# Mixing work of a spectral transform, placed anew over slots, two PSUM banks and ScalarE's queue

## The diff under test

The 67 mixing steps stand in even slots as before, the last 24 spread a little wider (the last from slot 134 to 138). S1 goes from odd slots to even ones and from bank d0 to d1; S5 goes from offsets 2 and 4 of a tile to 1 and 3 and from d1 to d0. In a TensorE slot S4 comes first after F2's high part, then F2's low part, then S3; before it was S3, S4, low part. On ScalarE the threshold's `below` stands between two operations of the group, on VectorE `soft` stands ahead of `remainder`, and `measure` comes one slot later. TensorE waits for the first operation of `measure` alone, which reads the bank. The loads of a tile (`load_zp`) are issued in other slots.

```diff
+LAST_K = 3 * K2 - PRE
+S2_SLOTS = [2 * i for i in range(LAST_K)] + [2 * (LAST_K + (26 * i + 11) // 23) for i in range(K2)]
-S1_SLOTS = slots_at(range(4), (1, 3, 5, 7)) + slots_at(range(5, 9), (1, 3, 5, 7))
+S1_SLOTS = slots_at(range(4), (0, 2, 4, 6)) + slots_at(range(5, 9), (0, 2, 4, 6))
-S5_AT = {t * SLOTS + 2 + 2 * half: (t + 1) * KH + half for t in range(NT - 1) for half in range(KH)}
+S5_AT = {t * SLOTS + 1 + 2 * half: (t + 1) * KH + half for t in range(NT - 1) for half in range(KH)}
+ENTRY = [t for t in range(2, NT) if len(tile_parts(t)) == 2]
+ZP_AT = {((t - 1) * SLOTS if t in ENTRY else (t - 2) * SLOTS + 5): t for t in range(2, NT)}
+def sums_read(q):
+    return 3 * sum(1 for at in Y_AT if at <= q) - 2
...
 # TensorE, slot q
                 for r in done:
                     group_f2_hi(r)
-                if q - 1 in S2_AT:
-                    c = S2_AT[q - 1]
-                    pe.wait_ge(e4, PRE)
-                    pe.wait_ge(m_t, c)
-                    pe.wait_ge(e5l, KH + done_by(S5_AT, q - 1, 0))
-                    step_s3(c, d1[:, :])
                 if q - 3 in S2_AT:
                     c = S2_AT[q - 3]
                     pe.wait_ge(e4, c)
                     pe.wait_ge(e2, 2 * done_by(S2_AT, q - 1, PRE))
-                    pe.wait_ge(e1, done_by(S1_AT, q - 1, 2 * S1N))
-                    pe.wait_ge(k_top, sum(3 for n in range(B) if Y_AT[n] < q))
+                    pe.wait_ge(e5l, KH + done_by(S5_AT, q - 1, 0))
+                    pe.wait_ge(k_top, sums_read(q - 1))
                     step_s4(c, d0[:, :])
...
                 for r in done:
                     group_f2_lo(r)
+                if q - 1 in S2_AT:
+                    c = S2_AT[q - 1]
+                    pe.wait_ge(e4, PRE)
+                    pe.wait_ge(m_t, c)
+                    pe.wait_ge(e1, done_by(S1_AT, q - 1, 2 * S1N))
+                    step_s3(c, d1[:, :])
                 if q + 2 < NS:
                     group_f1(q + 2)
...
                 if q in S2_AT:
                     step_s2(S2_AT[q], d0[:, :])
                 if q in S1_AT:
-                    step_s1(S1_AT[q], d0[:, :])
+                    pe.wait_ge(e4, PRE)
+                    pe.wait_ge(m_t, PRE + sum(1 for s in S2_AT if s + 1 <= q))
+                    pe.wait_ge(e1, done_by(S1_AT, q - 1, 2 * S1N))
+                    step_s1(S1_AT[q], d1[:, :])
                 if q in S5_AT:
-                    step_s5(idx, d1[:, :])
+                    step_s5(S5_AT[q], d0[:, :])
...
 # ScalarE, group(q + 1, S2_AT.get(q - 2)) in slot q
                 act.activation(ring(sq, q), h, ACT.Square, scale=scales(q // SLOTS, 3)).then_inc(n_sq, 1)
+                if c is not None:
+                    below(c)
                 act.activation(ring(num, q), h, ACT.Identity, bias=scales(q // SLOTS, 4),
...
-                if q - 2 in S2_AT:
-                    below(S2_AT[q - 2])
...
 # VectorE, slot q
-                if q in Y_AT:
-                    n = Y_AT.index(q)
+                if q - 1 in Y_AT:
+                    n = Y_AT.index(q - 1)
                     measure(n, d0)
...
                 if 0 <= q - 1 < NS:
                     rounded(q - 1)
+                if q - 2 in S2_AT:
+                    soft(S2_AT[q - 2])
                 if 0 <= q - 2 < NS and late(q - 2):
                     remainder(q - 2)
-                if q - 2 in S2_AT:
-                    soft(S2_AT[q - 2])
```

More of the change, by code:

```diff
@@ L109, in slots_at @@
     return [t * SLOTS + o for t in tiles for o in offsets]
-S2_SLOTS = (slots_at(range(4), (0, 2, 4, 6)) + slots_at([4], (0, 2, 4)) + slots_at(range(5, 10), (0, 2, 4, 6)) + slots_at([10], (0, 2, 4, 5))
-            + slots_at(range(11, 17), (0, 2, 4, 6)))
-S1_SLOTS = slots_at(range(4), (1, 3, 5, 7)) + slots_at(range(5, 9), (1, 3, 5, 7))
+LAST_K = 3 * K2 - PRE
+S2_SLOTS = [2 * i for i in range(LAST_K)] + [2 * (LAST_K + (26 * i + 11) // 23) for i in range(K2)]
+S1_SLOTS = slots_at(range(4), (0, 2, 4, 6)) + slots_at(range(5, 9), (0, 2, 4, 6))
 EARLY_S1 = {u: S1N + 4 + i for i, u in enumerate((4, 5, 7, 8, 9, 11, 12, 13, 15, 16, 17, 18))}
@@ L118 @@
 S1_AT = {q: 2 * S1N + i for i, q in enumerate(S1_SLOTS)}
-S5_AT = {t * SLOTS + 2 + 2 * half: (t + 1) * KH + half for t in range(NT - 1) for half in range(KH)}
+S5_AT = {t * SLOTS + 1 + 2 * half: (t + 1) * KH + half for t in range(NT - 1) for half in range(KH)}
 NK = B * K2
 C_AT = {c: q for q, c in S2_AT.items()}
-Y_AT = [C_AT[n * K2 + K2 - 1] + 3 if n * K2 + K2 - 1 >= PRE else -1 for n in range(B)]
+Y_AT = [C_AT[n * K2 + K2 - 1] + 3 if n * K2 + K2 - 1 >= PRE else -2 for n in range(B)]
 W_AT = 16
+ENTRY = [t for t in range(2, NT) if len(tile_parts(t)) == 2]
+ZP_AT = {((t - 1) * SLOTS if t in ENTRY else (t - 2) * SLOTS + 5): t for t in range(2, NT)}
 def z_slot(c):
@@ L377, in _ @@
                         load_x(g // 2 + 4)
-                if q % SLOTS == 1 and 1 <= q // SLOTS < NT - 1:
-                    load_zp(q // SLOTS + 1)
+                if q in ZP_AT:
+                    load_zp(ZP_AT[q])
                 for t in [t for t in range(NT) if f2_slot(t * SLOTS + SLOTS - 1) + 1 == q]:
@@ L542, in _ @@
                     group_f2_lo(r)
+                if q - 1 in S2_AT:
[4 more added lines that the diff above has]
+                    step_s3(c, d1[:, :])
                 if q + 2 < NS:
                     group_f1(q + 2)
-                if q in S2_AT or q in S1_AT:
+                if q in S2_AT or q in S5_AT:
                     pe.wait_ge(e4, PRE + sum(1 for s in S2_AT if s + 3 <= q))
-                    pe.wait_ge(k_top, sum(3 for n in range(B) if Y_AT[n] < q) + sum(1 for n in range(B) if Y_AT[n] == q))
                     pe.wait_ge(e2, 2 * done_by(S2_AT, q - 1, PRE))
-                    pe.wait_ge(e1, done_by(S1_AT, q - 1, 2 * S1N))
+                    pe.wait_ge(e5l, KH + done_by(S5_AT, q - 1, 0))
+                    pe.wait_ge(k_top, sums_read(q))
                 if q in S2_AT:
@@ L606, in evacuate_s5, with group @@
                                scale=scales(t, 0)).then_inc(e5, 1)
-            def group(q):
+            def group(q, c=None):
                 h = h_ps[q % 2][:, :, 0:cols(q)]
@@ L655, in _ @@
                 if q - 1 in S1_AT:
-                    evacuate_s1(S1_AT[q - 1], d0[:, :])
+                    evacuate_s1(S1_AT[q - 1], d1[:, :])
                 if q - 1 in S5_AT:
-                    evacuate_s5(S5_AT[q - 1], d1[:, :])
+                    evacuate_s5(S5_AT[q - 1], d0[:, :])
                 if 1 <= q < NS - 1:
-                    group(q + 1)
+                    group(q + 1, S2_AT.get(q - 2))
                 for t in [t for t in range(NT) if f2_slot(t * SLOTS + SLOTS - 1) == q]:
@@ L834, in _ @@
                 if q - 1 in S5_AT:
-                    split_lo(S5_AT[q - 1], d1[:, :])
+                    split_lo(S5_AT[q - 1], d0[:, :])
                 if 0 <= q - 2 < NS and late(q - 2):
```

## The program it belongs to

```python
# x: (4, 3008, 256); w_r, w_i: (256, 256); w_in: (256, 2048); w_out: (2048, 256); all float32
X = np.fft.rfft(x, axis=1)
Yr = X.real @ w_r - X.imag @ w_i + b_r
Yi = X.real @ w_i + X.imag @ w_r + b_i
Yr = np.sign(Yr) * np.maximum(np.abs(Yr) - 0.01, 0.0)
Yi = np.sign(Yi) * np.maximum(np.abs(Yi) - 0.01, 0.0)
y = np.fft.irfft(Yr + 1j * Yi, n=3008, axis=1)         # then reshaped to 12032 tokens x 256

h = y @ w_in
P = a[0] + a[1] * h + a[2] * h * h + a[3] * h * h * h
Q = 1.0 + np.abs(b[0]) * np.abs(h) + np.abs(b[1]) * h * h
out = (P / (Q + 1e-06)) @ w_out
```

## Where the time went without the edit

| | before |
|---|---|
| time, median of 3 runs | 1530.75 us |
| profiled execution, its time | 1532.46 us |
| its span | 1530.4 us |
| TensorE matmul busy (PE) | 1425.2 us (93%) |
| VectorE busy (DVE) | 1350.4 us (88%) |
| ScalarE busy (ACT) | 1224.3 us (80%) |
| GpSimd busy (POOL) | 637.9 us (42%) |
| chain that ended last | PE 46%, DVE 32%, issue 10%, ACT 9% |

### One profiled run, no edit

How to read it: one execution, slowest core, us unless ns; L and a number is a source line. 1 busy time by engine, 2 the same in 40 slices (tenths; PEclk the granted TensorE clock), 3 DMA queues, 4 the chain that set the end, 5 groups by cost and what they waited for, 6 DMA issues and landing times.

```text
span 1530.4 us, 20334 instructions
## 1 busy us (share of the span) xinstructions
PE 1425.2 (93%) x6994; PEld 1000.0 (65%) x6994; DVE 1350.4 (88%) x1473; ACT 1224.3 (80%) x1673; POOL 637.9 (42%) x420
## 2 busy tenths in 40 slices
PE   7998999999989999999989999999989999999987
PEld 3885666666656666667657677667656666666665
DVE  0355988989989899899989999999989999999998
ACT  3577788788777888788778888788869899999885
POOL 0001444344344444344434444444445555555555
PEclk9999999999999999999999999999999999999998
DMA  9866566566445564554545554555445555554443
GB/s 280 253 206 157 123 137 134 121 143 130 104 111 116 133 139 96 130 124 96 125 84 109 116 127 94 114 118 108 91 104 105 94 109 107 114 112 100 88 91 66
DMA packets 97686, 187.93 MB, mean 123 GB/s; under 512 B 11121, under 2 KB 57521, under 8 KB 97585
## 3 DMA queue, kind: packets, MB, share of 16 engines
q0 software_dynamic: 29952, 98.58, 35.2%
q1 hardware_dynamic: 67632, 88.05, 19.6%
HBM read 50.54 MB, written 37.49 MB: 58 GB/s over the span
## 4 chain that ended last, share of the span: by engine, by line
PE 46%; DVE 32%; issue 10%; ACT 9%; DMA 2%; POOL 1%; SPq 0%; ACTq 0%; DVEq 0%; POOLq 0%
PE h_ps L447 15%; DVE num L821 7%; PE o_ps L472 5%; DVE num L814 5%; DVE den L808 5%; DVE g_hi L803 5%; DVE ythr L709 5%; PE d L406 4%; PE d L407 3%; PE o_ps L460 3%; PE o_ps L462 3%; PE d L413 3%; ACT sq L617 2%; DVE num L826 2%; ACT num L618 2%
## 5 line engine op out<-in xcount | busy, mean ns | idle before, releaser
L863 POOL TENSOR_TENSOR g_lo<-num,sq 128x940 fp32r<-128x940 f32 (+1 forms) x208 | 467.0, 2245 | 203.3 <-DVE num L814 203.0
L855 POOL DMA_DIRECT2D den<-sq x208 | 182.8, 879 | 683.1 <-ACT sq L617 385.8
L460 PE MATMUL o_ps<-g_hi,wout_hi 128*128 128x470 f32 (+1 forms) x832 | 345.2, 416 | 0.0
L462 PE MATMUL o_ps<-g_hi,wout_lo 128*128 128x470 f32 (+1 forms) x832 | 310.5, 374 | 0.0
L447 PE MATMUL h_ps<-yt_hi,win_hi 128*128 128x470 f16 (+1 forms) x832 | 303.7, 365 | 5.6 <-DVE num L826 5.6
L447 PE MATMUL h_ps<-yt_lo,win_hi 128*128 128x470 f16 (+1 forms) x832 | 301.6, 362 | 0.0
L447 PE MATMUL h_ps<-yt_hi,win_lo 128*128 128x470 f16 (+1 forms) x832 | 301.3, 362 | 0.0
L614 ACT ACTIVATE den<-h_ps,coef 128x940 f32<-128x940 f32 (+1 forms) x208 | 213.9, 1028 | 73.9 <-PE h_ps L447 56.6
L472 PE MATMUL o_ps<-g_lo,wout_hi 128*128 128x470 f32 (+1 forms) x832 | 231.0, 400 | 43.8 <-POOL g_lo L863 43.8
L826 DVE SCALAR_TENSOR_TENSOR num<-num,coef,h_ps 128x940 f32<-128x940 f32 (+1 forms) x208 | 244.5, 1175 | 5.0
L803 DVE SCALAR_TENSOR_TENSOR g_hi<-num,a_sb,sq 128x940 fp32r<-128x940 f32 (+1 forms) x208 | 244.7, 1177 | 4.5 <-ACT sq L676 4.5
(11 more groups left out here) (90 smaller groups left out, 1440.1 us busy)
## 6 DMA issues: line engine op xcount, KB each, us to landing
den<-sq POOLq DMA_DIRECT2D x200, 470.0 KB, 4.4
spec<-s1w SPq DMA_DIRECT2D x64, 192.0 KB, 3.2
z_in<-spec SPq DMA_DIRECT2D x96, 128.0 KB, 3.3
spec<-s_out SPq DMA_DIRECT2D x96, 128.0 KB, 3.2
xw<-in_x SPq DMA_DIRECT2D x31, 384.0 KB, 4.4
out_t<-o_sb SPq DMA_DIRECT2D x25, 470.0 KB, 4.5
zp_in<-spec SPq DMA_DIRECT2D x22, 480.0 KB, 4.7
inv_in<-in_inv SPq DMA_DIRECT2D x96, 64.0 KB, 2.3
```

Source lines behind the costliest of these rows:

```text
L460: pe.matmul(o_ps[:, h, 0:w], wout_hi[:, f, h * P:(h + 1) * P], g_hi[q % 3][:, j, 0:w], start=f == 0, stop=False)
L462: mm = pe.matmul(o_ps[:, h, 0:w], wout_lo[:, f, h * P:(h + 1) * P], g_hi[q % 3][:, j, 0:w], start=False, stop=False)
L863: pool.tensor_tensor(g_lo[r % 2][:, :, 0:cols(r)], ring(num, r), ring(sq, r), ALU.mult).then_inc(n_g, 1)
```

## A guess before measuring

TensorE and VectorE were taken as both nearly full in the mixing stage, with TensorE the limit after the change, and VectorE alone in the last tiles. 1530.75 - 46 + 12 - 8 gives about 1488 us, range 1468 to 1512.

## On the chip

New time over old: 0.9605, so faster.

The kernel after takes 1470.57 us (median of 4 runs, 1469.52 to 1470.74) against 1530.59 us before: a ratio of 0.9605, 95% interval 0.9589 to 0.9622, or 60.0 us less. The profiled execution has a span of 1467.7 us.

The account below looks back on a forecast made before the run.

Parts of the forecast that it names:

- Both engines are nearly full in the mixing stage, VectorE alone in the last tiles, where nothing is to be gained: First 17 of 26 tiles: TensorE 95.51, VectorE 92.47 us of 100; last tiles: VectorE 99.35, no gain booked.
- The wait of S3 for yt_lo, 37.9 us, goes nearly whole: Mixing stage, TensorE: 32 waits in shared bank d1, 37.9 us, expected to go nearly whole with S5 in d0.
- At a change of batch 8.0 us of VectorE's waiting go: At batch changes: VectorE waited 8.0 us in three places; measuring one slot later removes that.
- About 12 us come back as new waits, since F2's low part stands earlier, g_lo starts later and neg delays num: Mixing steps: about a fourth of the 46 us removed is given back, 12 us in the sum.
- the forecast's other side: Each of 67 mixing steps makes TensorE wait about 1 us for g_lo, some 1550 us; slower by over 0.2%: 0.10.
- About 8 us for the freed VectorE time that lay on the path: VectorE in mixing: some 2 us freed per step, mostly slack; about 8 us of further gain booked.
- The two failed terms: The 12 us given back as new waits and the 8 us gained from freed VectorE time on the path.
- the first term: TensorE's S3 waiting for yt_lo in the mixing stage: 37.9 us of removed waits.
- the second: VectorE's waits at a change of batch: 8.0 us removed by measuring one slot later.

## Review

### Why the prediction was right

The time was forecast at 1488 us, 1468 to 1512, and faster; it is 1470.57 us. The direction and the place held, the size was 18 us short, and two steps of the sum failed. The 60.0 us have two causes.

**The main cause, about 46 us: TensorE no longer stops for yt_lo,** the lower half of S5's result, which VectorE reads. The inverse product S5 and the channel mixing S3 shared a bank, and S3 opened the next slot before VectorE had read the bank: 37.9 us in 32 waits. With banks, slots and TensorE's order changed, and the thresholding left in its old place in both queues, the kernel took 1470.63 us, all of the gain (this kernel had the later measuring too), and TensorE was busy for 99.74 us of 100 in the mixing stage. That wait had two parents: with the thresholding alone moved, and the banks as before, it fell to 4.1 us and the time to 1494.96 us. Between the kernel before with only the measuring moved and the kernel after, the profiled spans differ by 47.4 us (1515.1 and 1467.7); TensorE's wait for yt_lo went from 39.5 us to nothing, its wait for g_lo over the whole span from 32.2 to 28.6 us, and its busy time from 1419.6 to 1414.8 us, 47.9 us together. Which part of the bank move is needed (S5's bank, S1's bank, S4 ahead of S3) was not tried one by one, nor were the wider spread of the last mixing steps and the moved loads tried alone.

**The second cause, 14.5 to 14.9 us: the batch change.** With the measuring one slot later and TensorE waiting for its first operation alone, and nothing else changed, the kernel before took 1516.72 us instead of 1531.58. With the measuring one slot earlier again, the kernel after took 1485.03 us instead of 1470.57; these two come from different rounds, which differ by about 1 us.

The steps of the forecast:

- *Both engines are nearly full in the mixing stage, VectorE alone in the last tiles, where nothing is to be gained.* Right: 45.6 us per tile before and 45.5 after without mixing.
- *The wait of S3 for yt_lo, 37.9 us, goes nearly whole.* Right; no such row is left. The term was too small: the regular part of the gain is 46 us, as worked out above, of which the wait itself is 39.5 us; the rest, in TensorE's busy time and its waits for g_lo, was not traced to single operations.
- *At a change of batch 8.0 us of VectorE's waiting go.* The mechanism was right, the price was read from the wrong engine. VectorE's wait is the start of a cascade: three late operations, GpSimd standing for 7.56 us before g_lo, TensorE for 6.00 us, and a granted clock that falls to 0.50 in that stop and is still low for the matmuls behind it. TensorE's three stops were 6.00, 4.44 and 6.91 us long. It was worth 14.5 to 14.9 us. The Trainium skill, "TensorE: Matmul & The Clock Gate", section "What's actually happening", says that the clock is set by how busy the engine has lately been, at 1.2 or 2.4 GHz. The trace agrees, with 0.50 from 422 us, while TensorE stood (419.38 to 425.38 us), and full clock again from 429 us.
- *About 12 us come back as new waits, since F2's low part stands earlier, g_lo starts later and neg delays num.* This step failed: nothing came back. In the mixing stage (150 to 1180 us) TensorE waited for g_lo for 19.3 us before, 7.4 us with the measuring alone moved and 7.2 us after; the fall is that of the batch changes, and the new order added nothing. The thresholding ahead of the remainder costs 0.42 us, and it waited for neg, its operand from ScalarE, only 22 times there, 20.2 us. The mechanism itself exists: with neg alone put back the thresholding waited for it 65 times, 68.1 us, TensorE's waits for g_lo came to 23.6 us in that stage, and the kernel took 1493.41 us. This is also what became of the forecast's other side, 67 new waits of 1 us: the earlier neg keeps them away.
- *About 8 us for the freed VectorE time that lay on the path.* Failed. The thresholding did fall from a mean of 1346 to 421 ns, 88.7 us in all, which is 1.3 us for each of the 67 steps where 2 us were forecast. But put back in both queues (mean 1003 ns) it changed nothing (1470.63 us): once the wait for yt_lo is gone TensorE is the limit, and VectorE's time is slack.

The two failed terms, 12 us of loss and 8 us of gain, nearly cancel, and that is luck. What was missing is 8 us in the first term, 6.5 us in the second, and the 4 us by which the two failed terms lowered the gain: 18 us.

### What to carry to other kernels

When two full engines run in order and share a bank, ask for each reader of the bank where it stands in its own queue against where the next writer stands in its; a wait seen there can be taken away from either side, and here the two cures did not add. Price a rare stop by the engine at the end of its cascade, with the slow clock behind it, and not by the first wait in it. An operation moved ahead of one that releases another engine needs its own input early too: without that it cost 22.8 us here.

### What the runs showed of the hardware

- One operation of 128x256 with two SBUF inputs took 0.42 us on VectorE if it started ahead of GpSimd's g_lo, even by 0.17 us (647.40 against 647.57), and 2.33 us if it started 0.16 us behind it (647.40 against 647.24). g_lo took 2.33 and 2.21 us in these two cases.
- A stop of TensorE of 4.41 us was followed by four F2 matmuls at 1.94 us, the same as after 6.00 us; after a stop of 1.27 us, with the granted clock at 1.00, they took 1.13 us.
